# Routing between two feed-forward stages: logits copied ahead of the rows, constants made earlier, one segmented scan for the running count

## The chip, the cores and the metric

The kernel runs on one core of a Trainium2 chip. The metric is the device time of one execution in microseconds; the median of three executions is compared. All times in the profile are microseconds from the start of the profiled execution's span, unless marked ns. PE is TensorE, DVE is VectorE, ACT is ScalarE, POOL is GpSimd, and SP is the engine whose queue issues most transfers.

## The reference

Three layers work on the same 3072 rows of 384 columns. The first is a recurrent attention with a complex decay, the second a feed-forward layer with the function h cos(h), the third a mixture of 8 experts with one expert for each token:

```python
logits = x @ w_gate
e_idx = np.argmax(logits, axis=1)
probs = softmax(logits)                 # 1e-09 is added to the sum
gate_w = probs[np.arange(N), e_idx]
eom = 1.0 / (1.0 + np.exp(-(x @ w_output_gate)))
for e in range(E):
    mask = e_idx == e
    h = np.maximum(x[mask] @ w1[e], 0.0)
    out[mask] = gate_w[mask, None] * eom[mask, e, None] * (h @ w2[e])
```

## The kernel before

**The stages.** The first stage (attention) ends near 290 us, the second (feed-forward with the cosine) at 678.6 us, the routing lies between 678.6 and 716.6 us, and the experts' products fill the rest. All engines are programmed by hand: each has its own list of instructions in program order, and semaphores with written-out counts join them. There is no scheduler.

**The second stage** goes over 8 groups of 3 tiles of 128 tokens (`NG = 8`, `G = 3`, `NT = 24`), and in each group over 16 chunks of the hidden width (`FC`). PE's `into` makes a chunk's hidden values (semaphore `h_done`, 128 counts in all), ACT and DVE turn them into h cos(h) (`kr`, `rr`, `g_hi`, `g_lo`), and PE's `out_of` adds them up in banks 4 to 6, one bank for each tile. A bank holds 384 columns of the token's row and 16 logits beside them (8 of the gate, 8 of the output gate). When a group is done, ACT's `copy_x2` copies both out of the banks: logits into `lg` (semaphore `lg_copied`), rows into `x2` (semaphore `x2_copied`), which SP stores to DRAM. PE may begin the next group's sum in a bank only when that tile's row is copied.

**The routing** is one chain on DVE (function `routing`). `link` adds a semaphore step after an instruction and makes DVE wait for it, so the next instruction reads finished values. The chain finds each token's expert (`hot`, a one-hot over 8 experts), then takes two sums over tokens by PE (the place within a tile, and the totals of each tile, L1865 and L1866), adds the totals up over the 24 tiles (`cum`), rounds each expert's count up to slots of 128 tokens, and works out each token's slot and row. PE's L1871 then turns that into a table of tokens for each slot; there are 31 slots. DVE writes the table (`slot_tok`, `slot_src`), POOL gathers the rows of a slot by an indirect transfer (`xs`, L733), and PE turns them (L1882) and begins the products.

**The experts' stage** goes over the slots. For each one PE does 18 matmuls into the hidden width (L1906) and 24 out of it (L1926). The weights of three experts are held; each expert's weights come in 12 loads of 512 KB by SP (L652), two in flight at a time, and the loads of the first three experts start as soon as the last rows and logits are copied.

Of the kernel before, what the change touches and what calls it, by code (L numbers as in the profile page):

```python
# [18 lines left out]
ALU = mybir.AluOpType  # L19
# [7 lines left out]
P = 128  # L27
# [23 lines left out]
def build(nc, es, q, k, v, a_re, a_im, w_in, w_out, w_gate, w_og, w1, w2, out):  # L51
    B, H, S, D = q.shape
    C = S // P
    NT = B * C
# [8 lines left out]
    G = 3  # L63
# [149 lines left out]
    cum = [place(f"cum{n}", [P, E, NT]) for n in range(3)]  # L213
    erow = [place(f"erow{n}", [P, E]) for n in range(5)]
    strict = place("strict", [P, P])
    ones = place("ones", [P, P])
# [220 lines left out]
    def one(t, n):  # L437

        return t[:, bass.ds(n, 1), :].rearrange("p a m -> p (a m)")
# [243 lines left out]
    def _(pool):  # L683
# [36 lines left out]

        pool.wait_ge(lg_copied, NT)
        nc.gpsimd.memset(ones[:, :], 1.0).then_inc(rconst, 1)
# [33 lines left out]
    def _(act):  # L756
# [306 lines left out]
        def copy_x2(g):  # L1063
            wait_apart(act, act_passed, (out_done, FC * (g + 1)), (x2_stored, 16 * g))
            for t in range(G):
                nc.scalar.copy(one(lg, g * G + t), bank[4 + t][:, M:MG]).then_inc(lg_copied, 1)
                nc.scalar.copy(x2[:, t, :], bank[4 + t][:, 0:M]).then_inc(x2_copied, 1)

# [60 lines left out]
    def routing(dve):  # L1129
# [3 lines left out]
        def link(ins):  # L1133

            steps[0] += 1
            ins.then_inc(rchain, 1)
            dve.wait_ge(rchain, steps[0])

        ts, tt = nc.vector.tensor_scalar, nc.vector.tensor_tensor
        per_tile = [P, NT, E]  # L1140
        dve.wait_ge(lg_copied, NT)
        dve.wait_ge(rconst, 4)
        tt(strict[:, :], upto[:, :], ident[:, :], ALU.subtract)
        nc.vector.tensor_copy(iota_p[:, :], iota_i[:, 0:P])
        nc.vector.tensor_copy(iota_s[:, :], iota_i[:, 0:NS])
        nc.vector.tensor_copy(tok1[:, :], iota_i[:, P:P + NT])
        link(nc.vector.tensor_copy(eidx[:, :, :], iota_i[:, None, P + NT:P + NT + E].to_broadcast(per_tile)))
        gate, og = lg[:, :, 0:E], lg[:, :, E:2 * E]
        top, first, ogate, ege, total, row, srow = cols
# [21 lines left out]
        link(nc.vector.tensor_copy(cum[0][:, :, :], totals))  # L1171
        src, dst, by = 0, 1, 1
        while by < NT:
            nc.vector.tensor_copy(cum[dst][:, :, 0:by], cum[src][:, :, 0:by])
            link(tt(cum[dst][:, :, by:NT], cum[src][:, :, by:NT], cum[src][:, :, 0:NT - by], ALU.add))
            src, dst, by = dst, src, 2 * by
        link(tt(cum[2][:, :, :], cum[src][:, :, :], totals, ALU.subtract))
# [785 lines left out]
```

## Time and profile before

| | us |
|---|---|
| median of three executions | 1008.66 |
| lowest and highest | 1007.93, 1009.08 |
| the profiled execution's own time | 1006.33 |
| its span, first to last instruction | 1004.6 |
| PE busy | 906.4 (90%) |
| DVE busy | 653.0 (65%) |
| ACT busy | 700.4 (70%) |
| POOL busy | 262.6 (26%) |

The span is that of the one core. Busy times are averages over stages with different limits, so a stage has to be read by itself: PE is busy without a gap in most of the second and in nearly all of the experts' stage, and has little to do between 678.6 and 716.6 us.

### The profile page before, as it was taken

What the parts mean: (1) busy time and instruction counts of PE and PEld (TensorE: products, weight loads), DVE (VectorE), ACT (ScalarE), POOL (GpSimd) and SP (SyncE); (2) the same over time, 40 slices, a digit from 0 to 9 for tenths busy, and PEclk for the clock granted to TensorE, in tenths of its full rate; (3) what the DMA queues carried; (4) which work ended last, traced back from release to release, by engine and by line L of the source; (5) the groups of instructions that cost most, each with busy time, mean ns of one, the idle gap of its engine ahead of it and who ended that gap; (6) DMA issues with size and microseconds to landing.
All of it is one profiled execution on the core that took longest, in us unless ns stands there. A gap on an engine that the chain in (4) does not pass through costs nothing.

```text
span 1004.6 us, 22729 instructions
## 1 busy us (share of the span) xinstructions
PE 906.4 (90%) x7217; PEld 837.4 (83%) x7218; DVE 653.0 (65%) x1218; ACT 700.4 (70%) x1352; POOL 262.6 (26%) x274
## 2 busy tenths in 40 slices
PE   3669888899899999999999999993599999999995
PEld 1457767788799999999999999993489999999994
DVE  5788888888776656555555555558266666666662
ACT  7878878876875767676767676651187777778772
POOL 1000000000055454535353636350122222222211
PEclk9889999999999999999999999996699999999997
DMA  9765898546455656565655656557787788883110
GB/s 171 106 95 84 138 149 143 84 79 169 149 186 192 220 182 223 176 212 187 207 192 198 201 181 218 180 200 227 236 265 254 255 256 255 255 263 114 41 40 3
DMA packets 214623, 175.49 MB, mean 175 GB/s; under 512 B 155175, under 2 KB 162402, under 8 KB 214176
## 3 DMA queue, kind: packets, MB, share of 16 engines
q1 hardware_dynamic: 207472, 163.23, 58.8%
q0 software_dynamic: 3968, 10.82, 3.2%
q10 hardware_dynamic: 3120, 0.59, 0.4%
q8 instruction: 40, 0.66, 0.3%
q14 instruction: 23, 0.19, 0.1%
HBM read 114.79 MB, written 61.18 MB: 175 GB/s over the span
## 4 chain that ended last, share of the span: by engine, by line
PE 74%; ACT 6%; DVE 6%; issue 5%; DMA 5%; SPq 2%; ACTq 0%; DVEq 0%; POOL 0%; POOLq 0%
PE bank L1826 21%; PE bank L1815 19%; PE bank L1926 13%; PE bank L1906 13%; DMA wexp<-expert_parts 4%; PE bank L1755 2%; SPq L513 1%; PE bank L1712 1%; PE bank L1695 1%; PE bank L1735 1%; PE bank L1702 1%; PE bank L1882 1%; DMA gdec<-chunk_decays 1%; ACT hT L1095 1%; DMA ai<-in_a_im 1%
## 5 line engine op out<-in xcount | busy, mean ns | idle before, releaser
L1095 ACT COPY hT<-hB 32x256 f32<-32x256 f32 x310 | 125.3, 404 | 18.1 <-DVE hB L1622 14.9
L1826 PE MATMUL bank<-wout_hi,g_lo 128*128 128x400 f32 x384 | 131.9, 343 | 3.1 <-DVE g_lo L1581 3.1
L1030 ACT ACTIVATE kr<-bank 128x384 f32<-128x384 f32 x128 | 62.8, 491 | 102.4 <-PE bank L1815 102.3
L713 POOL TENSOR_TENSOR ew_lo<-ew_raw,ew_hi 128x512 fp32r<-128x512 f32 x96 | 129.1, 1345 | 14.5 <-issue 6.7
L1826 PE MATMUL bank<-wout_hi,g_hi 128*128 128x400 f32 x384 | 132.1, 344 | 0.0
L1826 PE MATMUL bank<-wout_lo,g_hi 128*128 128x400 f32 x384 | 132.0, 344 | 0.0
L1815 PE MATMUL bank<-x_hi,win_lo 128*128 (+1 forms) x384 | 129.0, 336 | 0.0
L1815 PE MATMUL bank<-x_hi,win_hi 128*128 (+1 forms) x384 | 128.8, 335 | 0.0
L1815 PE MATMUL bank<-x_lo,win_hi 128*128 (+1 forms) x384 | 128.6, 335 | 0.0
L711 POOL CAST ew_hi<-ew_raw 128x512 fp32r<-128x512 f32 x96 | 65.8, 685 | 238.4 <-DMA ew_raw<-in_moe_w 238.4
L1926 PE MATMUL bank<-wexp,hT_hi 128*128 x496 | 127.9, 339 | 0.0
L1576 DVE SCALAR_TENSOR_TENSOR rr<-bank,rr 128x384 f32<-128x384 f32 x128 | 71.2, 557 | 80.2 <-ACT rr L1038 80.2
L1570 DVE SCALAR_TENSOR_TENSOR rr<-kr,bank 128x384 f32<-128x384 f32 x128 | 70.7, 552 | 80.2 <-ACT kr L1030 79.9
L1906 PE MATMUL bank<-wexp,sT_hi 128*128 x372 | 117.1, 396 | 0.0
L1581 DVE TENSOR_TENSOR g_lo<-rr,g_hi 128x384 fp32r<-128x384 f32 x128 | 86.4, 675 | 8.5 <-ACT g_hi L1043 1.5
L1926 PEld LDWEIGHTS bank<-wexp,hT_hi 128*128 128x128 f32 x496 | 90.9, 190 | 0.0
L1926 PE MATMUL bank<-wexp,hT_lo 128*128 x248 | 86.4, 348 | 3.7 <-DVE hT_lo L1642 3.7
L742 POOL DMA_INDIRECT out_rows<-ys,idx_out x31 | 31.5, 1015 | 200.4 <-DVE idx_in L1609 101.9
L1906 PEld LDWEIGHTS bank<-wexp,sT_hi 128*128 128x128 f32 x372 | 70.8, 190 | 14.4
L1038 ACT ACTIVATE rr<-rr,halfpi 128x384 f32<-128x384 f32 x128 | 79.0, 617 | 4.2
L1906 PE MATMUL bank<-wexp,sT_lo 128*128 x186 | 73.6, 396 | 3.0 <-DMA wexp<-expert_parts 3.0
L1826 PEld LDWEIGHTS bank<-wout_hi,g_lo 128*128 128x128 f32 x384 | 72.1, 188 | 4.0 <-DVE g_lo L1581 3.9
(214 smaller groups left out, 1934.9 us busy)
## 6 DMA issues: line engine op xcount, KB each, us to landing
wexp<-expert_parts SPq DMA_DIRECT2D x96, 512.0 KB, 4.7
ew_raw<-in_moe_w SPq DMA_DIRECT2D x96, 256.0 KB, 3.0
expert_parts<-ew_hi SPq DMA_DIRECT2D x96, 256.0 KB, 2.0
expert_parts<-ew_lo SPq DMA_DIRECT2D x96, 256.0 KB, 2.4
ar<-in_a_re SPq DMA_DIRECT2D x24, 192.0 KB, 4.4
qs<-in_q SPq DMA_DIRECT2D x24, 192.0 KB, 3.4
ks<-in_k SPq DMA_DIRECT2D x24, 192.0 KB, 4.4
vs<-in_v SPq DMA_DIRECT2D x24, 192.0 KB, 3.4
```

What stands on the lines that cost most here:

```text
L711: nc.gpsimd.tensor_copy(ew_hi[:, i % PB, :], ew_raw[:, i % PB, :]).then_inc(piece_hi, 1)
L713: nc.gpsimd.tensor_tensor(ew_lo[:, i % PB, :], ew_raw[:, i % PB, :], ew_hi.bitcast(F32)[:, i % PB, :], ALU.subtract).then_inc(piece_split, 1)
L1030: nc.scalar.activation(kr[:, f % 2, :], bank[f % HB][:, 0:GT], ACT.Copy, bias=MAGIC).then_inc(k_round, 1)
L1038: nc.scalar.activation(r, r, ACT.Sin, scale=-TURN_DOWN, bias=halfpi[:, 0:1]).then_inc(cos_ready, 1)
L1095: last = nc.scalar.copy(hT[b * BLOCK:(b + 1) * BLOCK, :, q, :], hB[q * BLOCK:(q + 1) * BLOCK, :, b, :])
L1570: nc.vector.scalar_tensor_tensor(out=r, in0=k_now, scalar=MAGIC, in1=h, op0=ALU.subtract, op1=ALU.subtract).then_inc(red2, 1)
L1576: nc.vector.scalar_tensor_tensor(out=r, in0=bank[f % HB][:, 0:GT], scalar=TURN, in1=r, op0=ALU.mult, op1=ALU.mult).then_inc(g_full, 1)
L1581: nc.vector.tensor_tensor(g_lo[:, f % 2, :], rr[:, f % HB, :], g_hi.bitcast(F32)[:, f % 2, :], ALU.subtract).then_inc(g_ready, 1)
L1815: last = mm(bank[f % HB][:, 0:GT], w[:, kk, f * P:(f + 1) * P], x[:, bass.ds(g * G, G), kk, :], start=(m == 0), stop=(m == len(parts) - 1))
L1826: last = mm(bank[4 + t][:, 0:MG], a[:, f % 2, t * P:(t + 1) * P], w[f // FQ][:, f % FQ, :], start=(f == 0 and m == 0), stop=(f == FC - 1 a ...
L1906: last = mm(bank[1 + hf][:, :], x[:, kk, :], weights(at_e, part, kk * F2 + hf * 512, 512), start=(kk == 0 and m == 0), stop=(kk == KC - 1 ...
L1926: last = mm(bank[3 + par][:, 0:M], x[:, f, :], weights(at_e, part, W1N + f * M, M), start=(f == 0 and m == 0), stop=(f == FC2 - 1 and m == 2))
```

## The change

Four edits. In `copy_x2`, the three logits copies of a group are issued together ahead of the three row copies (this holds for all eight groups, though only the last group's logits are waited for by the routing). POOL's four constants and DVE's five wait for the last `h_done` in place of the last `lg_copied`; the wait for `lg_copied` now stands behind DVE's constants. DVE makes three new constants there (`segment`, ones with a zero at the first tile of each expert; `upto_now`, zeros). The running count over 24 tiles, ten instructions in five linked doubling steps, becomes one scan over all 192 elements of a partition, in which the product with `segment` sets the sum back at each expert's first tile. Two buffers are placed ahead of `strict`.

```diff
@@ -212,6 +212,8 @@
     erow = [place(f"erow{n}", [P, E]) for n in range(5)]
+    segment = place("segment", [P, E, NT])
+    upto_now = place("upto_now", [P, E])
     strict = place("strict", [P, P])
@@ -718,7 +720,7 @@
-        pool.wait_ge(lg_copied, NT)
+        pool.wait_ge(h_done, NG * FC)
         nc.gpsimd.memset(ones[:, :], 1.0).then_inc(rconst, 1)
@@ -1064,6 +1066,7 @@
             for t in range(G):
                 nc.scalar.copy(one(lg, g * G + t), bank[4 + t][:, M:MG]).then_inc(lg_copied, 1)
+            for t in range(G):
                 nc.scalar.copy(x2[:, t, :], bank[4 + t][:, 0:M]).then_inc(x2_copied, 1)
@@ -1138,13 +1141,17 @@
-        dve.wait_ge(lg_copied, NT)
+        dve.wait_ge(h_done, NG * FC)
         dve.wait_ge(rconst, 4)
+        nc.vector.memset(segment[:, :, :], 1.0)
+        link(nc.vector.memset(upto_now[:, :], 0.0))
+        link(nc.vector.tensor_copy(segment[:, :, 0], upto_now[:, :]))
         tt(strict[:, :], upto[:, :], ident[:, :], ALU.subtract)
         nc.vector.tensor_copy(iota_p[:, :], iota_i[:, 0:P])
         nc.vector.tensor_copy(iota_s[:, :], iota_i[:, 0:NS])
         nc.vector.tensor_copy(tok1[:, :], iota_i[:, P:P + NT])
         link(nc.vector.tensor_copy(eidx[:, :, :], iota_i[:, None, P + NT:P + NT + E].to_broadcast(per_tile)))
+        dve.wait_ge(lg_copied, NT)
@@ -1169,11 +1176,11 @@
         link(nc.vector.tensor_copy(cum[0][:, :, :], totals))
-        src, dst, by = 0, 1, 1
-        while by < NT:
-            nc.vector.tensor_copy(cum[dst][:, :, 0:by], cum[src][:, :, 0:by])
-            link(tt(cum[dst][:, :, by:NT], cum[src][:, :, by:NT], cum[src][:, :, 0:NT - by], ALU.add))
-            src, dst, by = dst, src, 2 * by
+        src = 1
+        link(nc.vector.tensor_tensor_scan(cum[1][:, :, :].rearrange("p e t -> p (e t)"),
+                                          segment[:, :, :].rearrange("p e t -> p (e t)"),
+                                          cum[0][:, :, :].rearrange("p e t -> p (e t)"),
+                                          0.0, ALU.mult, ALU.add))
         link(tt(cum[2][:, :, :], cum[src][:, :, :], totals, ALU.subtract))
```

On ACT, the end of the last group before the change, with the semaphores that each instruction waits for in brackets (`x_131` is the tile `x2`, `small` and `col` are the routing's):

```order
L1066 COPY lg<-bank 128x16 [waits x2_stored,out_done]
L1067 COPY x_131<-bank 128x384
L1066 COPY lg<-bank 128x16
L1067 COPY x_131<-bank 128x384
L1066 COPY lg<-bank 128x16
L1067 COPY x_131<-bank 128x384
L1082 ACT_TABLE_LOAD
L1082 ACTIVATE small_139<-small_139 128x192 [waits rexp_in]
```

and with the change:

```order
L1068 COPY lg<-bank 128x16 [waits x2_stored,out_done]
L1068 COPY lg<-bank 128x16 x2
L1070 COPY x_131<-bank 128x384 x3
L1085 ACT_TABLE_LOAD
L1085 ACTIVATE small_139<-small_139 128x192 [waits rexp_in]
```

The third logits copy moved ahead of the first row copy; nothing was added. On DVE, the head of the routing before:

```order
L1581 TENSOR_TENSOR g_lo<-rr,g_hi 128x384 [waits g_hi_ready] x2
L1143 TENSOR_TENSOR strict<-upto,ident 128x128 [waits rconst,lg_copied]
L1144 CAST iota_p<-iota_i 128x128
L1145 CAST iota_s<-iota_i 128x31
L1146 CAST tok_165<-iota_i 128x24
L1147 CAST eidx<-iota_i 128x192
L1150 TENSOR_REDUCE col_146<-lg 128x24 [waits rchain]
```

and with the change:

```order
L1588 TENSOR_TENSOR g_lo<-rr,g_hi 128x384 [waits g_hi_ready] x2
L1146 MEMSET segment 128x192 [waits rconst,h_done]
L1147 MEMSET upto_now 128x8
L1148 COPY segment<-upto_now 128x8 [waits rchain]
L1149 TENSOR_TENSOR strict<-upto,ident 128x128 [waits rchain]
L1150 CAST iota_p<-iota_i 128x128
L1151 CAST iota_s<-iota_i 128x31
L1152 CAST tok_167<-iota_i 128x24
L1153 CAST eidx<-iota_i 128x192
L1157 TENSOR_REDUCE col_146<-lg 128x24 [waits lg_copied,rchain]
```

Three instructions came in, and the wait for the logits moved from the first constant to the first use of the logits. On DVE, the running count before (`cum_153` to `cum_155` are `cum[0]` to `cum[2]`):

```order
L1171 COPY cum_153<-bank 128x192 [waits counts,rchain]
L1174 COPY cum_154<-cum_153 128x8 [waits rchain]
L1175 TENSOR_TENSOR cum_154<-cum_153 128x8x23
L1174 COPY cum_153<-cum_154 128x8x2 [waits rchain]
L1175 TENSOR_TENSOR cum_153<-cum_154 128x8x22
L1174 COPY cum_154<-cum_153 128x8x4 [waits rchain]
L1175 TENSOR_TENSOR cum_154<-cum_153 128x8x20
L1174 COPY cum_153<-cum_154 128x8x8 [waits rchain]
L1175 TENSOR_TENSOR cum_153<-cum_154 128x8x16
L1174 COPY cum_154<-cum_153 128x8x16 [waits rchain]
L1175 TENSOR_TENSOR cum_154<-cum_153 128x8x8
L1177 TENSOR_TENSOR cum_155<-cum_154,bank 128x192 [waits rchain]
```

and with the change:

```order
L1178 COPY cum_153<-bank 128x192 [waits counts,rchain]
L1180 SCALAR_TENSOR_TENSOR cum_154<-segment,cum_153 128x192 [waits rchain]
L1184 TENSOR_TENSOR cum_155<-cum_154,bank 128x192 [waits rchain]
```

Ten instructions became one of 192 elements; the instructions on either side are the same.

## Rows read from the trace of the kernel before

**Rows 1.** Busy time by stretch: us, each engine's busy time, PE clock, DMA share, GB/s.

```profile
678.00:683.50 5.50, 0.56 (x4) 0.23 (x2) 2.84 (x12) 2.76 (x7) 0.60 (x4) 1.00 0.45 130
683.50:717.00 33.50, 13.46 (x56) 12.41 (x57) 20.52 (x84) 0.95 (x3) 2.36 (x2) 0.50 0.77 248
716.50:721.00 4.50, 4.44 (x11) 3.48 (x12) 0.00 (x0) 0.20 (x1) 0.00 (x0) 0.50 0.77 228
732.00:900.00 168.00, 168.00 (x879) 152.89 (x878) 110.43 (x277) 131.07 (x294) 39.26 (x38) 1.00 0.81 257
```

**Rows 2.** Timeline from the routing's table to the first expert product: start, us.

```profile
695.37 10.50 PE L1871 MATMUL bank<-pick_s,pick 128*128 128x62 f32 x48 [10.11 <-DVE pick_s L1212]
...
708.27 1.36 POOL L733 DMA_INDIRECT xs<-x_rows,idx_in  x1 [27.93 <-DVE idx_in L1609]
...
714.33 0.88 PE L1882 MATMUL bank<-ident,xs 128*128 128x128 f32 x3 [8.46 <-DMA xs<-x_rows,idx_in]
...
715.75 0.56 DVE L1613 TENSOR_TENSOR sT_lo<-bank,sT_hi 128x384 fp32r<-128x384 f32 x1 [8.47 <-ACT sT_hi L1089]
...
716.56 0.79 PE L1906 MATMUL bank<-wexp,sT_lo 128*128 x1 [1.36 <-DMA wexp<-expert_parts]
```

**Rows 3.** SP's issues of expert loads, and the gathers' time to landing.

```profile
680.59 52.66 SPq L652 DMA_DIRECT2D wexp<-expert_parts  x24
...
709.40 0.33 SPq L652 DMA_DIRECT2D wexp<-expert_parts  x1
...
767.66 0.33 SPq L652 DMA_DIRECT2D wexp<-expert_parts  x1
...
DMA to landing us min/median/max: 3.0/5.3/6.1
```

**Rows 4.** Experts' stage: two pieces of the chain (start, us), and PE's waits from 731 us on.

```profile
716.56 6.49 PE bank L1906 x18
...
753.29 4.13 PE bank L1906 x18
...
PE bank L1926 <- DVE hT_lo L1642: 3.7, 2, 3.0
```

**Rows 5.** ACT's timeline behind the last product of the second stage.

```profile
678.60 0.17 ACT L1066 COPY lg<-bank 128x16 f32<-128x16 f32 x1 [2.72 <-PE bank L1826]
678.67 0.49 ACT L1067 COPY x<-bank 128x384 f32<-128x384 f32 x1
...
679.47 0.22 ACT L1066 COPY lg<-bank 128x16 f32<-128x16 f32 x1
...
680.09 1.28 ACT L1082 ACT_TABLE_LOAD   x1
```

**Rows 6.** Timeline of DVE at the head of the routing.

```profile
675.91 0.56 DVE L1581 TENSOR_TENSOR g_lo<-rr,g_hi 128x384 fp32r<-128x384 f32 x1 [1.07 <-ACT g_hi L1043]
680.45 0.29 DVE L1143 TENSOR_TENSOR strict<-upto,ident 128x128 f32<-128x128 f32 x1 [3.97 <-POOL iota_i L727]
...
681.24 0.35 DVE L1150 TENSOR_REDUCE col<-lg 128x24 f32<-128x192 f32 x1
```

**Rows 7.** DVE's timeline: the running count, and the instructions that bound a scan.

```profile
685.43 0.30 DVE L1164 RECIPROCAL col<-col 128x24 f32<-128x24 f32 x1
...
686.15 0.36 DVE L1171 COPY cum<-bank 128x192 f32<-128x192 f32 x1
686.54 0.17 DVE L1174 COPY cum<-cum 128x8 f32<-128x8 f32 x1
...
688.73 0.35 DVE L1177 TENSOR_TENSOR cum<-cum,bank 128x192 f32<-128x192 f32 x1
...
691.22 0.62 DVE L1194 TENSOR_TENSOR small<-cum,bank 128x192 f32<-128x192 f32 x1
```

**Rows 8.** ACT's and PE's timeline where the second group begins.

```profile
326.44 0.49 ACT L1067 COPY x<-bank 128x384 f32<-128x384 f32 x1
...
327.49 0.34 PE L1826 MATMUL bank<-wout_hi,g_lo 128*128 128x400 f32 x1
```

## The prediction

> **What bounds the kernel now.** I read the busy time by stretch first. From 732 to 900 us PE is busy for all of the 168 us at the full clock, and the same view of the second stage shows nothing else; but between 678 and 717 us PE does almost nothing of its own accord, and DVE is the engine with work [rows 1]. So the change can only count between the last product of the second stage, behind which ACT's copies start at 678.60 [rows 5], and the first product of an expert at 716.56 [rows 2], and what it saves there is kept if the 288 us behind are bound by PE.
>
> Next the timeline of that gap, followed backwards. The row of the first expert product names a weight load as what ended its wait [rows 2]. I don't take that at its word. SP keeps two loads in flight and issues the load numbered n when the one numbered n-2 has landed; there are 24 issues from 680.59 to 733.25, one in 2.28 us, and the one at 709.40 is the fourteenth, load 13 counted from 0, so the last of expert 0's twelve loads (load 11) had landed by then [rows 3]. The other thing that the product waits for, `sT_lo`, ended at 715.75 + 0.56 = 716.31, and the product followed 0.25 later [rows 2]. So the wait that ended last is the routing's: DVE's chain, PE's table L1871, POOL's gather at 708.27, its rows at PE at 714.33, the split at 716.31. The weights have 716.56 - 709.40 = 7.2 us to spare.
>
> Behind it, PE's waits from 731 us on add up to 3.7 us and none of them is for a load [rows 4]. The slots repeat with PE as their only piece, and the whole sequence hangs on its first slot, so an earlier start moves the end by as much.
>
> **The change part by part.**
>
> *Logits ahead of rows, last group.* The third logits copy started at 679.47 and ended at 679.69. A 16-column copy holds up the next instruction by 0.07 (678.60 to 678.67) [rows 5], so three in a row start at 678.60, 678.67 and 678.74 and the last ends at 678.74 + 0.22 = 678.96. If they didn't overlap at all, the end would be 678.60 + 3 x 0.22 = 679.26. I take 678.96, since the overlap is what the row shows.
>
> *Constants made during the products.* Before, POOL's four constants began only behind the logits; DVE's first own one at 680.45 had waited 3.97 for the last of them, and the first use of the logits came at 681.24 [rows 6]. With the change POOL passes its wait as soon as the last hidden chunk is made and its last piece is split, near 672 us; its work then lies beside the products of the last chunks. DVE is behind its last `g_lo` in program order, which ends at 675.91 + 0.56 = 676.47 [rows 6]. From there it needs 681.24 - 680.45 = 0.79 for the old constants and, for the three new ones, at most what three small linked instructions take: the 8-element copy is 0.17 and the 192-element copy 0.36 [rows 7], so 0.36 + 0.17 + 0.17 with three steps of about 0.04 is 0.8. All constants are done by 676.5 + 1.6 = 678.1, while the logits come at 678.96: 0.9 us of cover. If that cover were gone, each us over it would come off the saving. What is queued behind the new wait on DVE is only the routing. The first use of the logits moves from 681.24 to about 679.0: **2.25 us** (1.95 without the overlap).
>
> ACT's table load starts behind the row copies as before, at 680.09, and ends at 681.37 [rows 5]; ACT's exponential is asked for 3.0 us behind the first use of the logits, now at 682.0, so the load stays hidden with 0.6 to spare. The row copies end when they did, so SP's store and the weight loads don't move; nothing is passed on SP's queue.
>
> *The scan.* The doubling ran from 686.54 to the next instruction at 688.73, 2.19 us [rows 7]. No scan stands in this trace, so I bound it. From below: no other two-input instruction over 192 elements is under 0.35 [rows 7], giving 2.19 - 0.35 - 0.03 = 1.81 saved. From above: the slowest work for each element that I find is the reciprocal, 0.30 for 24 elements where the 8-element copy has 0.17; that is (0.30 - 0.17) / 16 = 8 ns for an element if all of the difference is put on the extra ones, and 0.17 + 184 x 0.008 = 1.64 for 192, giving 0.5 saved. Between the ends I go by the slowest two-input instruction over 192 elements, L1194 at 0.62 [rows 7], since a scan too has two inputs and one output: 2.19 - 0.62 - 0.03 = **1.55 us**. The cost of an element at full rate is by the rows (0.36 - 0.17) / 184 = 1.03 ns.
>
> The Trainium skill, page "DVE: opcode table, instruction layouts, handler registers and perf-mode slots", section "Datapath and trigger behaviour", says that the built-in scan runs at half throughput; by that the 192 elements would take another 0.2, so 0.56 in all and a saving of 1.60 as an estimate. No row here shows it yet. Were it as quick as a plain instruction, the sum would be 0.26 better than mine.
>
> *The other groups.* In each of seven group changes the first row copy now stands behind two more small copies, 0.14 us. It started at 326.44 and ended at 326.93, and PE asked for the bank at 327.49 [rows 8]: 0.56 spare, 0.42 left. The third row copy ends when it did. Cost nothing.
>
> *Behind the count.* Everything else on the chain keeps its length. L1871 runs 10.50 us for 48 matmuls at half clock [rows 1, 2] and stays so: PE has still been almost idle since 678.6, which is what the fall of the clock followed. The gather took 714.33 - 708.27 = 6.06, the top of the 31 gathers' 3.0 to 6.1 with a median of 5.3 [rows 3]; I keep 6.06, and note that a change of its place between the weight loads can hardly cost and may give 0.8.
>
> *Sum.* 2.25 + 1.55 = 3.8 us. First product at 712.8, span 1000.8, the profiled execution 1006.33 - 3.8 = 1002.5. That execution was 2.3 us under the median of the shown runs, 1008.66, so the median should come to 1008.66 - 3.8 = **1004.8**, 0.38% less. A difference of 0.2% (2.0 us) is about what a measurement of this kernel can tell from none.
>
> The first slot's 18 products took 6.49 us [rows 4], of which the first 4.5 at half clock [rows 1]; at full clock they take 4.13 [rows 4], and all at half clock about 18 x 0.43 = 7.7. The rise need not move with the start, so an execution can gain 2.4 or lose 1.2 there. This is the widest term of the range.
>
> **The rivals.**
>
> *The weights become the wait.* Expert 0 landed by 709.40 and the first product would be at 712.8, so 3.4 us are left. The gathers of slots 0 and 1 (192 KB each) now fall beside loads 10 and 11; at the 248 GB/s of that stretch [rows 1] both cost the loads 1.6 us, so 711.0, still ahead. The third expert's last load landed by 767.66 [rows 3], and its first use follows from the 4 and 3 slots that the reference's inputs give to experts 0 and 1: slot 7, at 753.3 + 3 x 8.65 = 779.2 [rows 4], moved to 775.4. If the loads did become the bound, about 2 us would be left: 1006.7. For it speaks only that the loads run at the highest rate of the kernel. Chance 0.07.
>
> *The scan is dear or a constant is late.* With the upper bound of 1.64 the saving is 2.25 + 0.5 = 2.75: 1005.9. Chance 0.12. If both are so, with the cover gone by 1 us, 1.75 and 1006.9. Chance 0.03.
>
> *Slower: row copies late at the group changes.* PE stalls seven times by the delay d less 0.56. To eat up 3.8 us, d must be 0.56 + 3.8 / 7 = 1.1, and to be 0.2% slower 1.4 us. Three small copies without any overlap are 0.66, a stall of 0.1 x 7 = 0.7 us. At d = 1.4 the time would be 1010.7. Chance 0.02.
>
> *It doesn't show.* The two savings are made, but the clock's rise falls badly and the gather at its worst: 3.8 - 1.2 - 0.6 = 2.0, 1006.7. Chance 0.06.
>
> *Forecast, and better than forecast.* As summed, with clock and gather where they were or a little better: 0.70 together, 1002.8 to 1006.2.
>
> **How the numbers follow.** The time is that of the likeliest case, 1004.8. The range is 1002.7 to 1006.8: below, the quick scan and half of the clock's 2.4 with part of the gather's 0.8; above, the dear scan with a little of the clock's loss. Faster 0.87, within 0.2% 0.10, slower 0.03: the last is the stalls and what I haven't seen, the middle the cases near 2 us.
>
> **What would show it.** Right: the third logits copy ends near 678.96 with the second stage's end at 678.6; DVE's `eidx` ends before 678.3, and its first use of the logits starts within 0.1 of the copy; the scan is one row of 0.5 to 0.65; L1871 starts 3.8 earlier; the gather has 5 to 6 us; first product near 712.8; L1871 at half clock. Wrong: a scan over 1 us, POOL's constants still running at 678, a gap of PE at a group change, or a first expert product more than 0.3 behind `sT_lo`, which would be the weights.

## The result and the profile after

The changed kernel took 1003.77 us (median of 16 executions, 1000.31 to 1006.55), the kernel before 1007.60 (16 executions, 1005.88 to 1009.56). The ratio is 0.9957 with a 95% interval of 0.9945 to 0.9970, so 3.0 to 5.5 us less. The forecast was 1004.8 in a range of 1002.7 to 1006.8, and 3.8 us less. It was counted from 1008.66, the median of three executions; over sixteen the kernel before stands 1.06 lower, and that accounts for the 1.0 us between 1004.8 and 1003.77.

The profiled execution of the changed kernel took 1004.13 us with a span of 1002.3. Its timeline on ACT and then on DVE, where [rows 5] and [rows 6] stood (start, us; a row that ends in x3 is three instructions merged):

```profile
677.82 0.32 ACT L1068 COPY lg<-bank 128x16 f32<-128x16 f32 x3 [2.72 <-PE bank L1833]
678.01 1.27 ACT L1070 COPY x<-bank 128x384 f32<-128x384 f32 x3
679.31 1.28 ACT L1085 ACT_TABLE_LOAD   x1
681.24 0.36 ACT L1085 ACTIVATE small<-small 128x192 f32<-128x192 f32 x1 [0.65 <-DVE col L1165]
...
675.68 0.22 DVE L1146 MEMSET segment<- 128x192 f32 x1
...
676.16 0.29 DVE L1149 TENSOR_TENSOR strict<-upto,ident 128x128 f32<-128x128 f32 x1
...
676.66 0.25 DVE L1153 CAST eidx<-iota_i 128x192 f32<-128x192 int32 x1
678.24 0.35 DVE L1157 TENSOR_REDUCE col<-lg 128x24 f32<-128x192 f32 x1 [1.32 <-ACT lg L1068]
...
683.15 0.36 DVE L1178 COPY cum<-bank 128x192 f32<-128x192 f32 x1
683.54 0.56 DVE L1180 TENSOR_TENSOR_SCAN cum<-segment,cum 128x192 f32<-128x192 f32 x1
684.13 0.35 DVE L1184 TENSOR_TENSOR cum<-cum,bank 128x192 f32<-128x192 f32 x1
```

The reader is to see three things. The logits end at 678.14, 0.32 behind the first copy, and the first use of them follows at 678.24: 0.42 from the first copy to the use, where it was 681.24 - 678.60 = 2.64 [rows 5, 6]. The constants were all done by 676.91, 1.3 us before the use. And the scan takes 0.56, with the subtraction 0.59 behind its start, where the doubling took 2.19 [rows 7].

The timeline from PE's table to the first expert product, where [rows 2] stood, with SP's issue of load 13 (the first one that shows that load 11 has landed) where [rows 3] had it:

```profile
690.77 10.50 PE L1878 MATMUL bank<-pick_s,pick 128*128 128x62 f32 x48 [8.51 <-DVE pick_s L1219]
...
703.66 1.36 POOL L735 DMA_INDIRECT xs<-x_rows,idx_in  x1 [32.37 <-DVE idx_in L1616]
...
709.95 0.87 PE L1889 MATMUL bank<-ident,xs 128*128 128x128 f32 x3 [8.68 <-DMA xs<-x_rows,idx_in]
...
711.37 0.56 DVE L1620 TENSOR_TENSOR sT_lo<-bank,sT_hi 128x384 fp32r<-128x384 f32 x1 [8.69 <-ACT sT_hi L1092]
...
712.18 0.79 PE L1913 MATMUL bank<-wexp,sT_lo 128*128 x1 [1.36 <-DVE sT_lo L1620]
...
710.48 0.33 SPq L654 DMA_DIRECT2D wexp<-expert_parts  x1
```

From the first logits copy to the first product it is now 712.18 - 677.82 = 34.36 us, where it was 716.56 - 678.60 = 37.96: 3.60 less. The parts are 2.64 - 0.42 = 2.22 for logits and constants, 2.19 - 0.59 = 1.60 for the scan, and the gather, which took 709.95 - 703.66 = 6.29 in place of 6.06, took 0.23 back. Expert 0's weights were in by 710.48, 1.4 us before the split rows ended at 711.93 (load 11 was issued at 704.50 and took 6.0 us to land by the trace, and SP's next issue followed at once).

Behind the first product the two executions differ by something that I had not counted. Busy time by stretch of the changed kernel, with PE's clock as the third figure from the end:

```profile
712.00:717.40 5.40, 5.22 (x12) 4.13 (x13) 0.00 (x0) 0.60 (x1) 0.00 (x0) 0.50 0.73 227
717.40:727.70 10.30, 6.83 (x31) 4.96 (x29) 4.71 (x13) 6.61 (x16) 1.99 (x2) 1.00 0.75 244
727.70:731.10 3.40, 3.18 (x11) 3.15 (x11) 3.31 (x9) 2.65 (x8) 0.00 (x0) 0.50 0.77 245
732.00:900.00 168.00, 168.00 (x875) 152.52 (x874) 107.77 (x269) 130.13 (x291) 39.45 (x39) 1.00 0.81 261
```

The clock rose at 717.4, 5.2 us behind the first product, and fell once more from 727.7 to 731.1 (the dip, below), in the first slot, after PE had been busy for 6.83 of 10.30 us. The chain that ends last shows the price. Its pieces up to the first slot's 24 products out of the hidden width, first of the changed kernel, then of the kernel before:

```profile
712.18 6.86 PE bank L1913 x18
...
721.47 5.68 DMA xs<-x_rows,idx_in
...
727.19 0.55 PE bank L1889 x3
727.74 0.22 issue
727.96 5.88 PE bank L1933 x24
```

```profile
716.56 6.49 PE bank L1906 x18
...
730.76 0.70 DVE hT_lo L1642
731.46 0.14 issue
731.61 4.42 PE bank L1926 x24
```

From first product to the end it took 290.1 us, before 288.0, and the 2.1 us lie in two places. The 24 products took 1.46 more (5.88 in place of 4.42), which is the second fall of the clock. They also began 15.78 behind the first product in place of 15.05: 0.37 of that is in the 18 products (6.86 in place of 6.49). The rest is the gather of slot 2, whose rows PE turns ahead of the 24 products: the hidden values (`hT_lo`) were ready at 727.44, but PE turned rows until 727.74. In the kernel before, that turning ended at 730.96 and the hidden values at 731.46, so the gather was not on the chain. From the third slot on, the slots follow each other by 8.65 us in both traces.

So this one execution shows 2.3 us less in its span: 3.6 us saved ahead of the first product, 2.1 lost behind it, and 0.8 that is not of the change, as its second stage ended at 677.8 and not at 678.6, with its first product already 1.2 us earlier (263.07 and 264.27). In both traces a group of the second stage takes 51.3 us. Over the sixteen executions the medians differ by 3.8.

### The profile page after: what moved, and what is told of

The parts are those of the page before. It is cut to its first block, busy times and chain, and to the rows that moved or that the text cites. A ratio compares the mean times of both kernels' runs of the same rounds, so it can differ in the third digit from the quotient of the medians.

```text
span 1002.3 us, 22724 instructions
## 1 busy us (share of the span) xinstructions
PE 908.3 (91%) x7217; PEld 840.2 (84%) x7218; DVE 653.8 (65%) x1212; ACT 700.8 (70%) x1352; POOL 259.8 (26%) x274
## 4 chain that ended last, share of the span: by engine, by line
PE 75%; DVE 8%; issue 6%; ACT 6%; DMA 3%; SPq 2%; DVEq 0%; ACTq 0%; POOL 0%; POOLq 0%
PE bank L1833 21%; PE bank L1822 20%; PE bank L1933 13%; PE bank L1913 13%; PE bank L1762 2%; DMA xs<-x_rows,idx_in 1%; SPq L515 1%; PE bank L1889 1%; PE bank L1878 1%; DVE aT L1367 1%; PE bank L1742 1%; DMA gdec<-chunk_decays 1%; PE bank L1719 1%; PE bank L1702 1%; PE bank L1709 1%
## 5 line engine op out<-in xcount | busy, mean ns | idle before, releaser
L713 POOL CAST ew_hi<-ew_raw 128x512 fp32r<-128x512 f32 x96 | 63.7, 664 | 240.7 <-DMA ew_raw<-in_moe_w 240.7
L1045 ACT CAST g_hi<-rr 128x384 fp32r<-128x384 f32 x128 | 65.3, 510 | 13.6 <-PE bank L1833 4.9
```

The source lines that it names most:

```text
L713: nc.gpsimd.tensor_copy(ew_hi[:, i % PB, :], ew_raw[:, i % PB, :]).then_inc(piece_hi, 1)
L1045: nc.scalar.copy(g_hi[:, f % 2, :], rr[:, f % HB, :]).then_inc(g_hi_ready, 1)
```

## Experiments

The stretch that I call the gap goes from the end of the second stage to the first expert product, the tail from there to the end of the span, both from the profiled execution. Gather is the time from POOL's start on slot 0 to PE's transposes of its rows. All in us, each from one execution.

| kernel | gap | gather | tail |
|---|---|---|---|
| before | 38.0 | 6.06 | 288.0 |
| changed | 34.4 | 6.29 | 290.1 |
| logits_first | 36.9 | 5.70 | 290.4 |
| constants_early | 36.6 | 6.11 | 288.2 |
| no_scan | 36.4 | 6.72 | 290.4 |
| loads_pause | 34.6 | 6.43 | 290.4 |
| rows_late | 35.0 | 6.07 | 288.5 |
| loads_late | 36.0 | 5.02 | 289.7 |
| pe_busy | 33.4 | 6.73 | 287.2 |
| before_busy | 35.3 | 5.40 | 285.8 |
| after_busy | 32.7 | 5.94 | 287.5 |
| busy_three | 33.0 | 6.90 | 288.2 |
| three_pause | 31.7 | 3.56 | 291.9 |
| busy_three_pause | 29.8 | 3.56 | 285.9 |

The first seven experiments ran once each, so their times can't be compared: logits_first 1009.11, constants_early 1005.29, no_scan 1008.09 and loads_pause 1004.99 beside 1005.68 for the kernel before; rows_late 1013.51, loads_late 1007.53 and pe_busy 1002.79 beside 1007.37. The sixteen executions of the kernel before alone lie 3.7 us apart, and in the traces of this study the second stage began anywhere from 263.1 to 265.9 us, though no kernel of it changes what stands ahead. These runs are read by stretch.

### The parts of the change by themselves

**logits_first**, the kernel before with one line:

```diff
                 nc.scalar.copy(one(lg, g * G + t), bank[4 + t][:, M:MG]).then_inc(lg_copied, 1)
+            for t in range(G):
                 nc.scalar.copy(x2[:, t, :], bank[4 + t][:, 0:M]).then_inc(x2_copied, 1)
```

> The kernel before with only the order of the copies changed: the three logits copies ahead of the three row copies, constants and doubling count as before. Read by the profile, from the first logits copy behind the second stage to the first use of the logits on DVE (2.64 us before, 0.42 after the whole change). My theory (the constants wait for the logits, so the copies' order is worth only the 0.7 us by which the third logits copy ends earlier): 1.9 to 2.0 us. Rival (the order brings most of the 2.2, the constants little): 1.2 or less. Stretch from the end of the second stage to the first expert product: 38.0 - 0.7 = 37.3 us, give or take 0.5 for the gather.

**constants_early**, the kernel before with the waits moved alone:

```diff
-        pool.wait_ge(lg_copied, NT)
+        pool.wait_ge(h_done, NG * FC)
...
-        dve.wait_ge(lg_copied, NT)
+        dve.wait_ge(h_done, NG * FC)
...
+        dve.wait_ge(lg_copied, NT)
         gate, og = lg[:, :, 0:E], lg[:, :, E:2 * E]
```

> The kernel before with only the constants moved ahead of the wait for the logits (no new constants, copies and doubling count as before). From the first logits copy to the first use of the logits: my theory 2.64 - 1.45 = 1.2 us (the third logits copy ends at 1.09, the use follows 0.1 later). Rival, that POOL's constants during the last products are slowed by or slow the products: constants ending later than the logits, 1.5 us or more, or a gap of PE in the last ten microseconds of the second stage. From the end of the second stage to the first expert product: 36.5 us, give or take 0.5.

The first logits copy and the first use of the logits, of logits_first and then of constants_early:

```profile
680.09 0.32 ACT L1066 COPY lg<-bank 128x16 f32<-128x16 f32 x3 [2.72 <-PE bank L1827]
...
681.97 0.35 DVE L1151 TENSOR_REDUCE col<-lg 128x24 f32<-128x192 f32 x1
```

```profile
678.76 0.17 ACT L1066 COPY lg<-bank 128x16 f32<-128x16 f32 x1 [2.72 <-PE bank L1827]
...
679.95 0.35 DVE L1151 TENSOR_REDUCE col<-lg 128x24 f32<-128x192 f32 x1 [2.64 <-ACT lg L1066]
```

1.88 and 1.19 in place of 2.64. The order of the copies is worth 0.76, the constants 1.45, and together they give the 2.22 of the changed kernel. The two are additive since each takes out another piece of one chain. The gap of constants_early, 36.6, is the 36.5 expected; that of logits_first, 36.9, is 0.4 under the 37.3, which is the gather's 5.70 in place of 6.06.

**no_scan**, the changed kernel with the doubling back:

```diff
-        src = 1
-        link(nc.vector.tensor_tensor_scan(cum[1][:, :, :].rearrange("p e t -> p (e t)"),
-                                          segment[:, :, :].rearrange("p e t -> p (e t)"),
-                                          cum[0][:, :, :].rearrange("p e t -> p (e t)"),
-                                          0.0, ALU.mult, ALU.add))
+        src, dst, by = 0, 1, 1
+        while by < NT:
+            nc.vector.tensor_copy(cum[dst][:, :, 0:by], cum[src][:, :, 0:by])
+            link(tt(cum[dst][:, :, by:NT], cum[src][:, :, by:NT], cum[src][:, :, 0:NT - by], ALU.add))
+            src, dst, by = dst, src, 2 * by
```

> The changed kernel with the ten-instruction doubling count put back in place of the scan (everything else as changed, the two new constants are still made). The count from its first instruction to the subtraction behind it: 2.19 us, as before, against 0.59 with the scan. From the end of the second stage to the first expert product: 34.4 + 1.6 = 36.0 us if the count is on the path alone (my theory); 34.4 if L1878, PE's table, or the weight loads set the time instead (rival).

```profile
685.22 0.18 DVE L1181 COPY cum<-cum 128x8 f32<-128x8 f32 x1
...
687.40 0.35 DVE L1184 TENSOR_TENSOR cum<-cum,bank 128x192 f32<-128x192 f32 x1
```

The count takes 2.18, and the gap is 36.4, 2.0 longer than with the scan: 1.6 for the count and 0.43 for a gather that took 6.72. The rival, that something else sets the time, is out. All three parts of the change are thus on the path by a test of their own.

### The two bounds near the path

**rows_late** tests where the rival on the slower side begins. The first tile's row is copied in 24 pieces in place of one:

```diff
-                nc.scalar.copy(x2[:, t, :], bank[4 + t][:, 0:M]).then_inc(x2_copied, 1)
+                cols_each = 2 * E if t == 0 else M
+                for c0 in range(0, M, cols_each):
+                    piece = nc.scalar.copy(x2[:, t, c0:c0 + cols_each], bank[4 + t][:, c0:c0 + cols_each])
+                piece.then_inc(x2_copied, 1)
```

> The changed kernel with the first tile's row of every group copied in 24 pieces of 16 columns in place of one copy, so that its last piece ends about 1.9 us behind the group's end (0.55 before the change, 0.76 with it), while PE asks for the bank 1.11 behind it. My theory of the rival's deciding point (PE stalls at each group change by what the first row copy passes that moment, and by nothing below it): about 0.8 us of stall at six changes and 0.5 at the seventh, the second stage 5.3 us longer, and nothing else moved. Rival (the wait is not on the path, or other engines make the time up): no stall of PE, second stage ends within 1 us of the changed kernel's 677.8.

PE's waits in the second stage (us in total, times, longest):

```profile
PE bank L1836 <- ACT x L1072: 6.7, 7, 1.0
```

Seven stalls as expected, 0.98 each and 0.76 at the seventh where I had 0.8 and 0.5: the pieces took 0.2 longer than I had worked out. So the row copies do have a deciding point about 0.56 behind where they ended, and the changed kernel, with 0.36 to spare at six changes and 0.68 at the seventh, stays on the free side of it. Two things came out otherwise than expected. The second stage took 8.7 us longer (423.4 from its first product to its last, in place of 414.7), of which the stalls are 6.7 and 2.0 stay unexplained. And the routing moved too: PE's table began 0.8 later behind the second stage, since ACT's table load and exponential stand behind the pieces (the exponential started at 692.52 and DVE had waited 1.36 for it, where it waited 0.54 in the changed kernel).

**loads_late** tests how much the weights had to spare:

```diff
         sp.wait_ge(lg_copied, NT)
+        sp.wait_ge(rchain, 16)
         for e in range(EXPERTS_HELD):
```

> The changed kernel with the first expert load held until DVE's subtraction behind the scan, some 4.8 us later than in the changed kernel. My theory (in the changed kernel the last load of expert 0 lands by 710.48, so 1.4 us before the split rows at 711.92, which set the first product at 712.18): weights become the wait, and the first product comes 4.8 - 1.4 = 3.4 us later, the stretch from the end of the second stage to it 34.4 + 3.4 = 37.8 us. Rival (the reserve is as large as the 7.2 us of the kernel before, or the loads run quicker when started later): the stretch stays at 34.4 to 35.

DVE's split rows, the first product, and SP's issue of load 13:

```profile
712.42 0.56 DVE L1621 TENSOR_TENSOR sT_lo<-bank,sT_hi 128x384 fp32r<-128x384 f32 x1 [7.45 <-ACT sT_hi L1093]
...
716.05 0.79 PE L1914 MATMUL bank<-wexp,sT_lo 128*128 x1 [4.18 <-DMA wexp<-expert_parts]
...
715.87 0.33 SPq L654 DMA_DIRECT2D wexp<-expert_parts  x1
```

Here the row that blames the weights is right: the product starts 0.18 behind load 13's issue and 3.07 behind the split rows. The gap grew by 1.6 only, where I expected 3.4. The rows account for it: the loads began 4.8 later as meant, but the twelve took 715.87 - 686.86 = 29.0 us in place of 710.48 - 679.80 = 30.7, which takes off 1.7, and the reserve ahead of the split rows takes off 1.4 to 1.5; 4.8 - 1.7 - 1.5 = 1.6. Load 13's issue is a sharp bound: load 11 landed at 715.85, 0.02 ahead of it. So the weights are the next bound, as expected, with 1.5 us of reserve in the changed kernel's trace. The twelve loads take 28.8 to 31.2 us from trace to trace with two in flight; what makes the difference, no run here separates.

**loads_pause**, the changed kernel with the loads held after expert 0's twelve:

```diff
             load_expert(e)
+            if e == 0:
+                sp.wait_ge(gathered[0], 16)
+                sp.wait_ge(gathered[1], 16)
```

> The changed kernel with SP's weight loads held after the twelve of expert 0 until the gathers of slots 0 and 1 have landed. Theory A (the gather's 6.29 us is contention with the weight loads, and the loads of expert 0 are slowed by it too): the gather of slot 0 takes 5.3 us or less, and the first product comes 0.8 or more earlier behind the gather's issue than the 8.5 us of the changed kernel. Theory B (the gather's time is its own: address generation and 128 short packets): it stays at 6.1 to 6.4 us and nothing moves. In both the later experts' weights land some 5 us later, which is inside their reserve of over 10 us, so the slots behind should not wait.

The gather took 710.62 - 704.19 = 6.43 and the gap 34.6. By its own terms theory B won; a later run (three_pause) showed that this test was too weak. Loads 9 and 10 were in flight when the gather started at 704.19, load 11 was issued at 705.06 and landed at 711.13, after the gathered rows. The pause took away only what comes behind load 11, and that changes nothing.

### The clock

**pe_busy**, the changed kernel with matmuls that nobody reads in PE's idle time; the counts are in the expectation:

```diff
+        def keep_busy(times):
+            for _ in range(times):
+                mm(bank[7][:, 0:2 * P], ident[:, :],
+                   ident[:, None, :].to_broadcast([P, 2, P]), start=True, stop=True)
```

> The changed kernel with matmuls that nobody reads, 128 x 256 of float32 into the unused bank 7, put into PE's idle time: 5 behind the second stage, 17 behind the totals, 1 ahead of each group of table matmuls, 9 behind the table, 3 and 3 in the first slots. It tests what the clock costs. Theory (the half clock from 680 to 717 and the dip at 728 come from PE's idling and cost: the table L1878 10.5 us where DVE needs 8, the first 18 products 6.9 in place of 4.1, the first slot's dip 2.1): the granted clock stays at full speed, the table stage ends up to 2.5 us sooner, the gather with it; the first product then waits for expert 0's weights at about 710.5 and comes 1.5 us sooner, and from it to the end it takes 285 to 286 us in place of 290.1. Rival (the clock falls all the same, since the table's 62-column matmuls don't hold it): the fillers run at half clock, the ones behind the table push the first transposes later, and the time is 0 to 3 us longer.

Two groups of the table's matmuls with an idle matmul between them, and the stretch behind the table:

```profile
693.44 1.10 PE L1887 MATMUL bank<-pick_s,pick 128*128 128x62 f32 x8 [1.90 <-DVE pick_s L1219]
694.38 0.65 PE L1872 MATMUL bank<-ident 128*128 128x256 f32 x2
694.87 1.00 PE L1887 MATMUL bank<-pick_s,pick 128*128 128x62 f32 x8
...
680.00:700.00 20.00, 17.43 (x101) 15.05 (x99) 17.30 (x63) 3.23 (x9) 0.00 (x0) 1.00 0.70 216
700.00:711.00 11.00, 5.11 (x28) 4.26 (x26) 3.25 (x17) 0.00 (x0) 2.36 (x2) 0.94 0.74 230
711.00:732.00 21.00, 18.12 (x71) 14.46 (x72) 7.51 (x18) 9.24 (x21) 2.00 (x2) 0.79 0.76 244
```

The clock stayed at the full 2.4 GHz through the table, which took 7.73 us (to 701.17) in place of 10.50, now paced by DVE. It fell at 709.7, after PE had been idle from 705.1 on. The gap came to 33.4, 1.0 less, and the tail to 287.2. Neither theory as put: most of the table's gain was there, but 1.1 of it went into DVE's last links, which the slow table had hidden (table's end to gather's start 3.5 in place of 2.4), 0.4 into the gather, and 0.2 into expert 0's weights: load 13 was issued at 713.65, 0.28 behind the split rows, and the product came at 713.84. Of the tail's 287.2, some 1.6 less than in the other traces lies in its last slots and has nothing to do with the first ones: there the clock did not fall, as in the others, 14 to 17 us ahead of the end.

**before_busy** and **after_busy** hold the clock in both kernels, with more of the same matmuls. The calls of before_busy, with what stands between them left out:

```diff
+        keep_busy(11)
...
+        keep_busy(22)
...
+                if n:
+                    keep_busy(1)
...
+        keep_busy(19)
...
+            if isinstance(s, int) and s == 0:
+                keep_busy(3)
...
+        keep_busy(3)
...
+        keep_busy(3)
```

> The kernel before with matmuls that nobody reads (128 x 256 of float32 into the unused bank 7) in PE's idle time: 11 behind the second stage, 22 behind the totals, 1 ahead of each group of table matmuls, 19 behind the table, 3 between the first transposes and the first product, 3 and 3 in the first slots. Theory (what the clock costs is there in either kernel): full clock from the second stage to the end of the last full slots; the table stage 2.8 us shorter as in the earlier run with fewer such matmuls, the first 18 products 4.1 in place of 6.5, no dip in the first slot, so 3 to 5 us under the kernel before: 1002.5 to 1004.5 by its median of 1007.6. Rival (the idle matmuls take what they give, or the clock falls behind the table all the same): within 1.5 us of the kernel before.

> The changed kernel with the same idle matmuls (6, 20, 1 for each group, 19, 3, 3, 3). It asks what the change is worth once the clock is held. Theory A (the weights of expert 0 now end the wait: the last of them land 32.7 us behind the second stage, which the changed routing plus a shorter table would pass): the first product at 33 us behind the second stage, and only 1 to 2.5 us under the kernel before with idle matmuls: 1000.5 to 1002. Theory B (the change keeps its whole 3.8 us): 999 to 1000.5, the first product 31.5 us or less behind the second stage. The spread of the executions should be smaller than the 6 us of the changed kernel, as the rise of the clock no longer falls at a random place.

before_busy: 1005.93 us, ratio to before 0.9976 (0.9958 to 0.9995). after_busy: 1000.59 us, ratio 0.9921 (0.9898 to 0.9944). The clock held until the last slots in both. The gaps are 35.3 and 32.7, so in the profiles the change was worth 2.7 in the gap and not 3.6, and theory A's reason accounts for 0.6 of the missing 0.9: in after_busy the split rows ended at 710.97 and the product came at 711.84, behind SP's load 13, 0.87 behind the rows where the rows alone ask for 0.25. The other 0.3 is the gathers, which differ by 0.54 here (5.40 and 5.94) and by 0.23 in the plain pair.

```profile
711.66 0.33 SPq L654 DMA_DIRECT2D wexp<-expert_parts  x1
...
711.84 0.49 PE L1923 MATMUL bank<-wexp,sT_lo 128*128 x1 [0.68 <-DMA wexp<-expert_parts]
```

The medians lie 5.3 apart, which by their intervals can be 2.7 as well. The spread did not shrink (997.1 to 1004.4 and 1001.4 to 1008.7), against my expectation: the clock in the first slots isn't what makes most of it. In the traces 2.9 us of difference lie already ahead of the second stage. Nor are the tails equal with the clock held (285.8 and 287.5): in after_busy the clock fell for 6.8 us in the last slots, in before_busy for 3.4, and its last slots took 1.2 longer. before_busy gave less than the 3 to 5 that I expected, by its median.

**busy_three**: three weight loads in flight. What PE waits for is counted to match, 64 steps on each of three semaphores for an expert in place of 96 on each of two (left out here).

```diff
-    part_in = [sem("part_in0"), sem("part_in1")]
+    part_in = [sem(f"part_in{n}") for n in range(3)]
...
-                wait(sp, part_in[n % 2], 16 * (n // 2))
+                wait(sp, part_in[n % 3], 16 * (n // 3))
```

> The changed kernel with idle matmuls and three weight loads in flight in place of two (three semaphores, four loads of each expert on each). Theory A of the run before (weights are the wait there) asks for a gain here: with more in flight the twelve loads take 26 to 29 us in place of 30.7, the first product waits for the split rows again, at about 32 us behind the second stage, 0.5 to 1.5 us sooner. Rival (two in flight already fill the transfer engines, or a third load slows the gather, which shares them, by as much): no gain, or a gather of 7 us and over and a loss of up to 1 us.

1001.02 us, ratio 0.9925 (0.9908 to 0.9942): no gain. Load 14, which shows load 11 landed, was issued at 702.81, 24.7 us behind the second stage, so the weights left the path; but the gather took 709.19 - 702.29 = 6.90 and ate it. The rival was right: what the weights gain the gather loses.

```profile
702.29 1.36 POOL L735 DMA_INDIRECT xs<-x_rows,idx_in  x1 [30.37 <-DVE idx_in L1616]
...
709.19 0.52 PE L1899 MATMUL bank<-ident,xs 128*128 128x128 f32 x3 [2.13 <-DMA xs<-x_rows,idx_in]
...
702.81 0.33 SPq L654 DMA_DIRECT2D wexp<-expert_parts  x1
```

The gather of slot 2, in the first slot, took 7.8 us here, and PE waited 2.6 us for it; that is why the tail is 288.2 although the clock held.

**three_pause** and **busy_three_pause** put three in flight together with the pause of loads_pause, so that expert 0 is in about when the gather starts. three_pause has none of the idle matmuls; busy_three_pause has them.

```diff
-    part_in = [sem("part_in0"), sem("part_in1")]
+    part_in = [sem(f"part_in{n}") for n in range(3)]
...
             load_expert(e)
+            if e == 0:
+                sp.wait_ge(gathered[0], 16)
+                sp.wait_ge(gathered[1], 16)
```

> The changed kernel without idle matmuls, with three weight loads in flight and SP held after the twelve loads of expert 0 until the gathers of slots 0 and 1 have landed. With three in flight the twelve had landed 24.7 us behind the second stage, ahead of the first gather's issue at 25.9, so the gather would run alone. Theory (the gather's 6.3 us is sharing with weight loads; alone the last gathers of the kernel take 3.0 to 3.5): gather 0 takes 3.0 to 4.0 us, the first product comes 31.5 to 32.3 us behind the second stage in place of 34.4, and the median is 2 to 3 us under the changed kernel: 1001 to 1002. Rival (the first gather is slow by itself, being the first, or three loads in flight are still landing): the gather stays over 5 us and the time within 1 us of the changed kernel's 1003.8.

> The same with the idle matmuls (6, 20, 1 for each group, 15, 3, 3, 3). Theory (clock, weights and gather each cost, and what one gives isn't taken back by the others any more): first product 29 to 30 us behind the second stage, 2.5 to 3.5 us under the run with idle matmuls and two loads in flight (1000.6), so 997 to 998.5. Rival (weights or DVE's own chain end the wait next): not under 999.5.

three_pause: 1001.49 us, ratio 0.9936 (0.9917 to 0.9955), an interval that still overlaps that of the change alone (0.9945 to 0.9970). busy_three_pause: **994.86 us**, ratio 0.9871 (0.9849 to 0.9893), the fastest version of the study, below both kernels. Gather, transposes and first product of busy_three_pause:

```profile
703.28 1.36 POOL L738 DMA_INDIRECT xs<-x_rows,idx_in  x1 [30.38 <-DVE idx_in L1619]
...
706.84 0.52 PE L1902 MATMUL bank<-ident,xs 128*128 128x128 f32 x3 [0.53 <-DMA xs<-x_rows,idx_in]
...
707.91 0.56 DVE L1623 TENSOR_TENSOR sT_lo<-bank,sT_hi 128x384 fp32r<-128x384 f32 x1 [5.62 <-ACT sT_hi L1095]
...
708.84 0.49 PE L1926 MATMUL bank<-wexp,sT_lo 128*128 x1 [0.17 <-issue]
```

The gather takes 3.56 with no load beside it, and 3.56 in three_pause too:

```profile
705.00 1.36 POOL L738 DMA_INDIRECT xs<-x_rows,idx_in  x1 [32.04 <-DVE idx_in L1619]
...
708.56 0.87 PE L1892 MATMUL bank<-ident,xs 128*128 128x128 f32 x3 [5.95 <-DMA xs<-x_rows,idx_in]
```

Load 11 landed at 703.70 in three_pause, 1.3 ahead of the gather's start; in busy_three_pause it landed at 703.98, 0.7 behind it. The gather of slot 1 starts 1.66 behind that of slot 0 in both. In three_pause the gap is 31.7 as expected, but in the profiled execution its tail was 291.9: PE waited 2.8 us for the gather of slot 2, which took 6.7 beside three loads, and the clock's dip in the first slot lasted 6.8 us, in which the 24 products took 6.7. The sooner start was paid back in that one, not in the median. Of what busy_three_pause gained over busy_three in the traces, 3.2 lie in the gap and 2.3 in the tail, where the gather of slot 2 took 4.8 and PE did not wait for it.

## Why the prediction was right, and where it was not

- **What ends the wait.** I set the row's weight load aside for the split rows. The profile after names `sT_lo` there, and loads_late shows how it looks when the weights really are the wait. Right.
- **Logits and constants, 2.25.** Measured 2.22. The copies overlapped a little less (0.32 in place of 0.36 to the last one's end) and DVE began 0.10 behind them. The three new constants took 0.48 where I allowed 0.8. logits_first and constants_early show the two parts apart, 0.76 and 1.45.
- **The scan, 1.55** (the sum written there, 2.19 - 0.62 - 0.03, is 1.54). Measured 1.60. The scan's row is 0.56. The Trainium skill, page "DVE: opcode table, instruction layouts, handler registers and perf-mode slots", section "Datapath and trigger behaviour", gives half throughput, from which I had 0.56 as an estimate: the trace agrees. My own number, from L1194's 0.62, was right to 0.06 by the neighbour that I picked, not by knowing the mechanism: that is luck.
- **Other groups, nothing.** Right, and rows_late shows the point from which it would not be.
- **The gather, "can hardly cost and may give 0.8": wrong in sign.** It cost 0.23 in the changed kernel and 0.66 in no_scan, each in one execution. I read the 31 gathers' 6.1 as a ceiling; slot 0's gather took 5.0 to 6.7 beside two weight loads, and 6.9 with three. The runs put 3.56 in its place when no load is in flight. Whether 0.23 is more than one kernel's gather differs by between executions, no run here shows.
- **The weights' reserve, 3.4 us, less 1.6 for the gathers beside them.** The loads lost 1.9 behind the end of the second stage: the issue of load 13 came at 710.48, not at the 708.6 that an unchanged pace gives, and 1.7 us ahead of the first product where 712.8 - 711.0 had left 1.8. So the rival's sum was right and the bare 3.4 was not. The rival did not decide, but with the clock held it did (after_busy, and 0.2 in pe_busy).
- **The clock, a range of 2.4 less to 1.2 more: too narrow.** I counted only the first 18 products. The dip in the first slot costs 1.3 to 1.6 us in the 24 products behind them and 2.4 in three_pause. The tails, 288.0 to 288.5 without it and 289.7 to 290.4 with it (without the idle matmuls, kernels of both kinds), hold the 18 products and slot 2's gather as well.
- **"The slots repeat with PE as their only piece".** Right from the third slot on. In the first slot the gather of slot 2 can end the wait: it did in the changed kernel's trace, for 0.4 us, and not in that of the kernel before. The prediction has no term for it.
- **The sum.** 3.60 in the gap against 3.8; there the term that was mis-sized is the gather's. The profiled execution was to take 1002.5 and took 1004.13: 2.1 in the tail and 0.2 in the gap, less the 0.8 by which its second stage ended sooner. That the medians differ by 3.8 too is partly luck, with an interval of 3.0 to 5.5 and tails that differ by 2 us from trace to trace.
- **The chances.** The cases put near 2 us have 0.07 + 0.03 + 0.06 = 0.16, where the summary gives the middle 0.10; they don't add up.

## What to carry to other kernels

Where several engines meet in one gap, follow the chain backwards and ask at each join what ended last by its own times; then write down how far away the second and the third are, since a saving is worth only the way to the next. Here the next ones were the weight loads and a gather that is slower beside them. Three loads in flight gave nothing by themselves, nor did holding back the later loads; both together, with PE's clock held, came out some 9 us under the changed kernel (994.86 and 1003.77, medians of two separate sets). And a test that takes away contention has to take away what is in flight together with the transfer, not only what comes behind it.

## What the runs showed of the hardware

- The segmented scan of 192 float32 elements takes 0.56 us, where a plain two-input instruction over as many takes 0.35 to 0.36 (one took 0.62). With (0.36 - 0.17) / 184 = 1.03 ns for an element of the plain one, the scan costs about 2 of these for each.
- The table's 48 matmul instructions with 62 moving columns ran for 10.5 us without a gap at 1.2 GHz and the clock did not rise. With the clock held at 2.4 GHz ahead of them and one idle matmul of 256 columns between each 8, it stayed there.
- A gather of 128 rows of 1536 bytes, from POOL's start to PE's use, takes 3.56 us with no weight load in flight (three_pause), 5.0 to 6.7 beside two loads of 512 KB, 6.9 beside three. Twelve such loads take 28.8 to 31.2 us two at a time and 22.7 three at a time, from the first issue to the one that shows the twelfth landed.
